# Attention followed by two MLPs: the later pairs' values product with stacked operands

**Trace summary.** One profiled execution on the slowest core, in us unless ns is written; L12 is line 12 of the kernel. 1 busy time (PEld: TensorE's weight loads), 2 busy tenths in 40 slices (PEclk: granted clock), 3 DMA queues, 4 the chain that ended last, 5 costly groups with the idle time before them and its releaser, 6 DMA issues.

```text
span 632.1 us, 9533 instructions
## 1 busy us (share of the span) xinstructions
PE 613.5 (97%) x2972; PEld 499.2 (79%) x2972; DVE 437.9 (69%) x968; ACT 356.4 (56%) x788; POOL 464.9 (74%) x601
## 2 busy tenths in 40 slices
PE   5989899999999999999999999999999999999996
PEld 2557788888878888878888888888888888888885
DVE  5674776676777767633222289888888888888885
ACT  5553555556656655532221277776676666777664
POOL 6678988878878788866776667766677666777672
PEclk9989999999999999999999999999999999999999
DMA  9465347531221211013322200000010000100001
GB/s 231 137 179 156 83 120 192 152 106 42 59 67 39 77 38 34 4 37 100 101 92 93 88 29 1 1 1 0 2 67 1 2 0 1 67 2 0 2 0 68
DMA packets 63321, 38.98 MB, mean 62 GB/s; under 512 B 8480, under 2 KB 57632, under 8 KB 63264
## 3 DMA queue, kind: packets, MB, share of 16 engines
q1 hardware_dynamic: 61664, 37.51, 20.5%
q10 hardware_dynamic: 1600, 0.79, 0.5%
HBM read 34.08 MB, written 3.15 MB: 59 GB/s over the span
## 4 chain that ended last, share of the span: by engine, by line
PE 90%; POOL 3%; DVE 3%; DMA 1%; issue 1%; ACT 1%; SPq 0%; POOLq 0%; DVEq 0%
PE ps L694 40%; PE ps L724 38%; PE ps L624 4%; PE ps L591 2%; PE ps L608 2%; PE ps L637 2%; PE ps L652 1%; PE ps L651 1%; PE ps L650 1%; DMA arena<-in_k_dram 1%; POOL wo_lo L496 1%; POOL wi_lo L484 1%; DMA counts<-in_sizes_dram 0%; POOL wo_hi L494 0%; POOL arena L510 0%
## 5 line engine op out<-in xcount | busy, mean ns | idle before, releaser
L694 PE MATMUL ps<-xT_hi,wi_lo 128*128 128x512 f32 x384 | 152.4, 397 | 0.0
L694 PE MATMUL ps<-xT_hi,wi_hi 128*128 128x512 f32 x384 | 150.0, 391 | 1.1 <-DVE g_lo L1155 1.1
L694 PE MATMUL ps<-xT_lo,wi_hi 128*128 128x512 f32 x384 | 150.2, 391 | 0.0
L484 POOL TENSOR_TENSOR wi_lo<-w_raw,wi_hi 128x512 fp32r<-128x512 f32 x96 | 124.3, 1295 | 7.9
L496 POOL TENSOR_TENSOR wo_lo<-w_raw,wo_hi 128x512 fp32r<-128x512 f32 x94 | 122.4, 1302 | 7.8
L479 POOL TENSOR_SCALAR wi_hi<-w_raw 128x512 fp32r<-128x512 f32 x96 | 59.6, 621 | 47.9 <-PE ps L694 45.3
L494 POOL TENSOR_SCALAR wo_hi<-w_raw 128x512 fp32r<-128x512 f32 x94 | 59.8, 636 | 45.2 <-PE ps L724 45.2
L1155 DVE TENSOR_TENSOR g_lo<-ps,g_hi 128x512 fp32r<-128x512 f32 x93 | 63.9, 687 | 32.9 <-ACT g_hi L923 32.6
L923 ACT ACTIVATE g_hi<-ps 128x512 fp32r<-128x512 f32 x93 | 56.0, 603 | 52.2 <-DVE ps L1147 46.0
L694 PEld LDWEIGHTS ps<-xT_hi,wi_hi 128*128 128x128 f32 x384 | 72.2, 188 | 16.0 <-issue 1.8
L694 PEld LDWEIGHTS ps<-xT_lo,wi_hi 128*128 128x128 f32 x384 | 72.1, 188 | 14.3 <-issue 0.2
(11 more groups left out here) (93 smaller groups left out, 1147.6 us busy)
## 6 DMA issues: line engine op xcount, KB each, us to landing
w_raw<-in_moe_w_in_dram SPq DMA_DIRECT2D x32, 256.0 KB, 2.9
w_raw<-in_moe_w_out_dram SPq DMA_DIRECT2D x32, 256.0 KB, 3.2
arena<-in_k_dram SPq DMA_DIRECT2D x59, 64.0 KB, 2.4
arena<-in_q_dram SPq DMA_DIRECT2D x56, 64.0 KB, 2.3
arena<-in_v_dram SPq DMA_DIRECT2D x12, 256.0 KB, 4.1
out_dram<-arena SPq DMA_DIRECT2D x12, 256.0 KB, 2.3
arena<-in_v_dram SPq DMA_DIRECT2D x10, 192.0 KB, 3.5
arena<-in_k_dram SPq DMA_DIRECT2D x3, 448.0 KB, 5.6
```

What stands on the lines that cost most here:

```text
L484: pool.tensor_tensor(wi_lo[:, n % 2], w_raw[:, n % NF, 0:512], wi_hi[:, n % 2].bitcast(F32), ALU.subtract).then_inc(wi_lo_done, 1)
L694: mm = pe.matmul(dst, ws[:, n % 2, w], xs[:, kd, tok], start=i == 0, stop=i == 3 * KD - 1)
```

**Timings so far.**

| | before |
|---|---|
| time, median of three runs | 627.65 us |
| the profiled execution's own time | 633.91 us |
| its span | 632.1 us |
| TensorE busy (PE) | 613.5 us, 97%, 2972 matmuls |
| VectorE busy (DVE) | 437.9 us, 69% |
| ScalarE busy (ACT) | 356.4 us, 56% |
| GpSimd busy (POOL) | 464.9 us, 74% |
| the chain that ended last | PE 90%, POOL 3%, DVE 3% |
| between 100 and 140 us: PE, DVE, ACT, POOL busy | 40.00, 26.28, 21.71, 33.62 us of 40 |

**Reference program.**

```python
# attention: 2 x 8 heads, 768 positions, head size 64; a key is kept if global or among the last n_local
scores = scale * np.matmul(q, k.transpose(0, 1, 3, 2)) + bias
scores = np.where(keep, scores, -1000000000.0)
a = np.exp(scores - np.max(scores, axis=-1, keepdims=True))
a = a / (np.sum(a, axis=-1, keepdims=True) + 1e-09)
x = np.matmul(a, v)                                    # then reshaped to 1536 tokens x 512
# first MLP, 512 -> 2048 -> 512
h = x @ w_in;  x = np.maximum(0.01 * h, h) @ w_out
# second MLP, 512 -> 2048 -> 512
h = x @ w_in2; g = P(h) / (Q(h) + 1e-06); out = g @ w_out2
```

**Modification.** The values of a head pair are stacked as (high, low) columns of each head, and the transposed weights as (high, low) halves of each head, so that one matmul per head and key half gives four quadrants of 64 x 128. Two of them lie in the other head's rows: ScalarE copies one crossed quadrant of each head to the head's own rows, and VectorE adds it to the two quadrants that lie there. The result is then split into its high part (ScalarE) and low part (VectorE). One matmul gives all four partial products of a head; the low-low quadrant is not used. VectorE adds after masking the next pair's scores and splits the keys after the inverse of the sums; ScalarE takes the exponentials first, then the high part of x, then that of the keys.

```diff
-        pt_hi = sb("pt_hi", [P, 2, 512], F32R)
-        pt_lo = sb("pt_lo", [P, 2, 512], F32R)
-        v_hi = sb("v_hi", [P, 2, 2, P], F32R)
-        v_lo = sb("v_lo", [P, 2, 2, P], F32R)
+        pt_stack = sb("pt_stack", [P, 2, 2, 2, 2, P], F32R)
+        v_stack = sb("v_stack", [P, 2, 2, 4, D], F32R)
...
+        def p_part(j, hl):
+
+            view = pt_stack[:, j % 2, halves(j)[0]:halves(j)[-1] + 1, :, hl]
+            return view[:, 0] if len(halves(j)) == 1 else view.rearrange("p s h c -> p (s h) c")
...
-                hi, lo = v_hi[:, j % 2, kept], v_lo[:, j % 2, kept]
+                hi, lo = v_stack[:, j % 2, kept, 0:4:3], v_stack[:, j % 2, kept, 1:3]
...
-                    pe.wait_ge(x_lo_done, 2 * (j - AHEAD))
+                    pe.wait_ge(x_summed, 4 * (j - AHEAD))
...
-                dst = ps[:, o_bank(j), 0:2 * P]
-                for half in halves(j):
-                    c = slice(2 * half * P, 2 * (half + 1) * P)
-                    pe.matmul(dst, v_hi[:, s, half], pt_hi[:, s, c], start=half == halves(j)[0], stop=False)
-                    pe.matmul(dst, v_lo[:, s, half], pt_hi[:, s, c], start=False, stop=False)
-                    mm = pe.matmul(dst, v_hi[:, s, half], pt_lo[:, s, c], start=False, stop=half == halves(j)[-1])
+                for h in range(2):
+                    dst = ps[:, o_bank(j), h * W:(h + 1) * W]
+                    for half in halves(j):
+                        mm = pe.matmul(dst, v_stack[:, s, half, 2 * h:2 * h + 2].rearrange("p a d -> p (a d)"),
+                                       pt_stack[:, s, half, h].rearrange("p l c -> p (l c)"),
+                                       start=half == halves(j)[0], stop=half == halves(j)[-1])
...
-            def split_x(j):
+            def cross_x(j):
+                act.wait_ge(o_ready, j + 1)
+                if j == AHEAD:
+                    act.wait_ge(early_x_done, AHEAD)
+                for h in range(2):
+                    r, other = (slice(a * D, (a + 1) * D) for a in (h, 1 - h))
+                    act.activation(x_all[r, 0], ps[other, o_bank(j), h * W:h * W + P], ACT.Copy).then_inc(x_crossed, 1)
+
+            def high_x(j):
                 i, hp = divmod(j, KD)
-                act.wait_ge(o_ready, j + 1)
-                for h in range(2):
-                    r = slice(h * D, (h + 1) * D)
-                    act.activation(xT_hi[r, hp, i * P:(i + 1) * P], ps[r, o_bank(j), h * P:(h + 1) * P],
-                                   ACT.Copy).then_inc(x_hi_done, 1)
+                act.wait_ge(x_summed, 4 * (j - AHEAD + 1))
+                act.activation(xT_hi[:, hp, i * P:(i + 1) * P], x_all[:, 1], ACT.Copy).then_inc(x_hi_done, 1)
...
                 if attend and AHEAD < j <= PAIRS:
-                    split_x(j - 1)
+                    cross_x(j - 1)
...
+                if attend and AHEAD <= j < PAIRS:
+                    exps(j)
+                if attend and AHEAD < j <= PAIRS:
+                    high_x(j - 1)
                 if attend and AHEAD <= j + 1 < PAIRS:
                     high_k(j + 1)
-                if attend and AHEAD <= j < PAIRS:
-                    exps(j)
                 if n < STEPS:
                     high_g(n)
...
+            def sum_x(j):
+                if j > AHEAD:
+                    dve.wait_ge(x_lo_done, j - AHEAD)
+                dve.wait_ge(x_crossed, 2 * (j - AHEAD + 1))
+                for h in range(2):
+                    r = slice(h * D, (h + 1) * D)
+                    dve.tensor_tensor(x_all[r, 1], ps[r, o_bank(j), h * W:h * W + P], x_all[r, 0], ALU.add
+                                      ).then_inc(x_summed, 1)
+                for h in range(2):
+                    r = slice(h * D, (h + 1) * D)
+                    dve.wait_ge(x_summed, 4 * (j - AHEAD) + 2 + h)
+                    dve.tensor_tensor(x_all[r, 1], ps[r, o_bank(j), h * W + P:(h + 1) * W], x_all[r, 1], ALU.add
+                                      ).then_inc(x_summed, 1)
+
             def low_x(j):
...
-                if attend and AHEAD < j <= PAIRS:
-                    low_x(j - 1)
                 if ends_block(n):
                     block_end(n, [2])
                 if attend and AHEAD <= j < PAIRS:
                     negated_scores(j)
+                if attend and AHEAD < j <= PAIRS:
+                    sum_x(j - 1)
                 if ends_block(n):
                     block_end(n, [3])
+                if attend and AHEAD <= j < PAIRS:
+                    inverse_sums(j)
                 if attend and AHEAD <= j + 1 < PAIRS:
                     low_k(j + 1)
-                if attend and AHEAD <= j < PAIRS:
-                    inverse_sums(j)
                 if n < STEPS:
                     leaky(n)
+                    if attend and AHEAD < j <= PAIRS:
+                        low_x(j - 1)
```

More of the change, by code:

```diff
@@ L138, in attention_mlp_mlp, with p_bank_part @@
         x_all = cut(11264, 2, P)
+        def p_part(j, hl):
+            view = pt_stack[:, j % 2, halves(j)[0]:halves(j)[-1] + 1, :, hl]
+            return view[:, 0] if len(halves(j)) == 1 else view.rearrange("p s h c -> p (s h) c")
+        def p_bank_part(j):
+            cols = ps[:, p_bank(j), half_cols(j, 2 * P)]
+            return cols.rearrange("p (a c) -> p a c", c=P)
         def hidden_at(n):
@@ L208, in attention_mlp_mlp @@
         early_x_done = sem("early_x_done")
+        x_crossed = sem("x_crossed")
+        x_summed = sem("x_summed")
         x_hi_done = sem("x_hi_done")
@@ L460, in split_v @@
                 kept = half_cols(j, 1)
-                src = v_in[:, i % 2, kept, hp * P:(hp + 1) * P]
+                src = v_in[:, i % 2, kept, hp * P:(hp + 1) * P].rearrange("p s (h d) -> p s h d", h=2)
                 pool.wait_ge(v_in_s[i % 2], 16 * fills(i)[1])
@@ L659, in x_ready @@
                 else:
-                    pe.wait_ge(x_lo_done, 2 * (j - AHEAD + 1))
+                    pe.wait_ge(x_lo_done, j - AHEAD + 1)
             def h_bank(n):
@@ L828, in split_p @@
                     act.wait_ge(o_ready, j - 1)
-                c = half_cols(j, 2 * P)
-                act.activation(pt_hi[:, j % 2, c], ps[:, p_bank(j), c], ACT.Copy).then_inc(pt_hi_done, 1)
+                act.activation(p_part(j, 0), p_bank_part(j), ACT.Copy).then_inc(pt_hi_done, 1)
             def make_tables(hp):
@@ L1114, in low_p @@
                 dve.wait_ge(pt_hi_done, j - AHEAD + 1)
-                c = half_cols(j, 2 * P)
-                dve.tensor_tensor(pt_lo[:, j % 2, c], ps[:, p_bank(j), c], pt_hi[:, j % 2, c].bitcast(F32),
-                                  ALU.subtract).then_inc(pt_lo_done, 1)
+                dve.tensor_tensor(p_part(j, 1), p_bank_part(j), p_part(j, 0).bitcast(F32), ALU.subtract
+                                  ).then_inc(pt_lo_done, 1)
             def inverse_sums(j):
@@ L1127, in inverse_sums @@
                     dve.reciprocal(rinv[:, c], reps[:, c]).then_inc(rinv_done, heads_at_once)
+            def sum_x(j):
[11 more added lines that the diff above has]
+                                      ).then_inc(x_summed, 1)
             def low_x(j):
                 i, hp = divmod(j, KD)
[L1131 to L1136, removed]
+                tok = slice(i * P, (i + 1) * P)
+                dve.wait_ge(x_hi_done, j - AHEAD + 1)
+                dve.tensor_tensor(xT_lo[:, hp, tok], x_all[:, 1], xT_hi[:, hp, tok].bitcast(F32), ALU.subtract
+                                  ).then_inc(x_lo_done, 1)
             def h_bank(n):
```

**Effect.** New time over old: 1.0322, so slower.

The changed kernel takes 649.71 us (median of four runs, 646.99 to 650.83) against 628.18 us before (626.48 to 629.41). It is slower by 21.5 us. The ratio on record, with its 95% interval, is 1.0322 (1.0292 to 1.0353); the quotient of the two medians is 1.0343.

A forecast was written before the change was run, and what follows sets the result against it. TensorE's matmuls were taken to set the pace (busy 613.5 of 632.1 us), helpers following closely. 1.0 us lost less 0.24 us saved, 0.76 us net over 27 steps, adds 20 us: 648 us, between 636 and 658.

The forecast's parts named there:

- The saving, 52 matmuls of 0.12 us, 6.2 us: TensorE's values products in 28 later pairs: 24 drop two of six matmuls, four one of three, starts 0.12 us apart; saves 6.2 us.
- Four additions of 288 ns put off the inverse by 0.7 us, and TensorE waits that long for the scaling in each step: VectorE between masking and inverse of row sums: additions total 1.15 us a pair; TensorE stands still some 0.7 us each step.
- Exponentials taken earlier cannot help: ScalarE's exponentials, ahead of the inverse: doing them earlier gains nothing, as VectorE's additions end later.
- The keys' low part behind the inverse delays the leaky step and, by 1.1 us, the low part of the transposed weights, which holds up the values product: VectorE after the inverse: keys' low part (0.42 us) moves there; later work slips 1.1 us, slack before values product absorbs little.
- 1.0 us lost less 0.24 us saved, 0.76 us over 27 steps, 20 us: Net over the later pairs' steps: 1.0 us lost, 0.24 us saved, so 0.76 us each over 27 steps, plus 20 us.

**Why the prediction was right.**

The main cause is the four VectorE additions that the stacked product needs. They lie between the masking of the scores and the inverse of the row sums, in a loop from one pair's scores to the next pair's that had next to no slack. TensorE then waits for GpSimd's scaling: of the 20.9 us that the 27 steps lost, 17.7 us lie between the scores and the transposes, which need it. Four such additions, put into a kernel in which only the order of the keys was changed, with nothing stacked and nothing copied, lengthened this part of a full step (a pair with both key halves) from 3.67 to 4.36 us in the steps ahead of pair 31. With the stacked product and the additions, but the old order of the keys, the kernel took 646.0 us; with the stacked product alone 623.3 us. The additions, with the copies that feed them, thus turn a gain of 6.0 us into a loss of about 17. The step grows from 6.92 to 7.84 us.

- *The saving, 52 matmuls of 0.12 us, 6.2 us.* Right: the stacked product alone took 623.28 us against 629.31 us, 6.0 us less. The profile's 0.28 us for each of these matmuls would have given 14.6 us; the distance of their starts was the price to take.
- *Four additions of 288 ns put off the inverse by 0.7 us, and TensorE waits that long for the scaling in each step.* Right: they measure 287 and 289 ns, and in one full step of each trace the inverse came 2.78 us after the scores instead of 2.07, 0.71 us later. In the whole execution TensorE's wait for the scaling went from 2.0 to 15.3 us. In the same step the transposes came 0.82 us later (4.47 us after the scores instead of 3.65). Two things make the difference. GpSimd's two scalings took 1.19 us instead of 0.95, the second of them beside VectorE's split of the keys; with the old order of the keys, where this split comes earlier, they took 0.94 us. And there was a little slack, where the forecast saw none: before, the transposes started 0.23 us after the matmul ahead of them, the usual distance, and 0.18 us after the scaling's end; afterwards they start 0.05 us after it, so 0.13 us of the delay cost nothing.
- *Exponentials taken earlier cannot help.* Right for the inverse: in that step they were ready 2.37 us after the scores and the additions ended 0.37 us later.
- *The keys' low part behind the inverse delays the leaky step and, by 1.1 us, the low part of the transposed weights, which holds up the values product.* The delay came: from the scores to the end of that low part 5.61 us before, 6.84 us after. Most of it runs beside the scaling's delay; what it adds, from the transposes to the values product, is 0.22 us in the same step, and that part of the 27 steps grew by 7.4 us. Putting the order of the keys back gave about 4 us, since the low part of the keys then delays the inverse instead. By itself the order is worth most of the loss: on the kernel before the order of the keys alone took 645.7 us, with the stacked product 641.0 us. But most of that came from pair 31 on (full steps of 7.13 us became 7.26 us ahead of it and 7.9 us behind it), when VectorE's subtractions fell beside GpSimd's instructions. Two loops through VectorE had next to no slack, and the change lengthens both. They overlap: on top of the stacked product the order costs 17.7 us, the additions 22.7 us, and both together 26.4 us.
- *1.0 us lost less 0.24 us saved, 0.76 us over 27 steps, 20 us.* Near: in the same step 0.82 us was lost before the transposes and 0.22 us behind them, 1.04 us, and 0.18 us saved, so 0.86 us in all (7.13 to 7.99). The four pairs with one key half lost 0.33 us a step, and all 27 together 20.9 us. That the loss of 1.0 us comes out so closely is partly luck: the longer scalings (0.24 us) and the slack (0.13 us) were both left out and work against each other. Why the change saves 0.18 us there and not 0.24 stays open.

**What to carry to other kernels.**

When one engine is busy 97% and its helpers 70%, look for the loop through the helpers from one step to the next. Lay the starts of one operation in successive steps side by side, follow what releases it, and price every operation that a change puts on that loop, whatever its engine's busy share. Work that fills a helper's wait is free only there; moved behind the event that it waited for, it can cost up to its full length. Parts of a change that lengthen different loops do not add up, so undoing one of them may show little although it alone would cost most of the whole.

**What the runs showed of the hardware.**

VectorE's subtractions of two SBUF tiles stretch when a GpSimd instruction runs at the same time, and end shortly after it. Before, the queries' low part took 0.77 us from 151.57 and ended 0.27 us after GpSimd's 0.61 us instruction that began at 151.46; with the order of the keys alone it took 1.50 us and ended 0.27 us after GpSimd's of 1.29 us. A subtraction of 128x128 took 0.29 us in the change and 1.24 us beside such an instruction, ending 0.15 us after it. So a helper's length depends on what it meets, and a shift of a few tenths can cost more than itself. The Trainium skill, "SBUF — State Buffer", section "SBUF: two separate sides", says that GpSimd and a VectorE instruction with two SBUF inputs share one pair of ports, which whichever starts first holds for its whole instruction. These ends agree. One row does not: in the change the second scaling took 0.72 us, against 0.47 us alone, beside a split of the keys that began 0.03 us later than it and took its usual 0.43 us. By the recorded starts the scaling was first and should have kept its length.

ScalarE's copies into the other half of the partitions cost no more than those into the same half: 274 ns against 272 ns for 64x128.
